# Loads of a chunk's inputs in seven parts instead of two

### What is the reference?

```python
# 1. a recurrence with a 40x40 state for each batch and head
for t in range(S):
    y[:, :, t] = einsum('bhd,bhde->bhe', r[t], state)
    Sa = einsum('bhde,bhe->bhd', state, a[t])
    state = state * w[t][..., None] - einsum('bhd,bhe->bhde', Sa, b[t])
    state = state + einsum('bhd,bhe->bhde', v[t], k[t])
# 2. mixing over the sequence (rank 32) and a wide layer
u = x + (x.T @ U @ V).T
x = u + maximum(u @ w_ch1, 0) @ w_ch2
# 3. four gated causal attention experts, head size 64, the two best by the gate
for e in range(4):
    a = softmax(causal(x @ wq[e] @ (x @ wk[e]).T / 8))
    out += weight_of(e) * (a @ (x @ wv[e]) @ wo[e])
```

### Which lines change?

EA is loaded in four parts of columns and LA in three. From chunk 4 on (EA) and chunk 2 on (LA), each part is issued after TensorE has filled a group of its own of the period: EA's with A2, B3, B1 and C2, LA's with A1, A3 and C3. For EA this is the period after the one whose `bk` issued the whole load, and for LA the period after the one whose o3 did. The consumers still wait for the whole of EA or LA (64 or 48 counts instead of 16). VT is as before.

```diff
+EA_PARTS = {"A2": (0, 4 * C), "B3": (4 * C, 8 * C), "B1": (8 * C, 8 * C + 3 * TOK // 2), "C2": (8 * C + 3 * TOK // 2, EA_COLS)}
+LA_PARTS = {"A1": (0, 4 * C), "A3": (4 * C, 8 * C), "C3": (8 * C, 12 * C)}
...
-            def load_ea(n):
-                sp.dma_start(at(EA, n)[:], t["ea"][n]).then_inc(ea_in[n % EA_DEPTH], 16)
-
-            def load_la(n):
-                sp.dma_start(at(LA, n)[:], t["la"][n]).then_inc(la_in[n % 2], 16)
+            def load_ea(n, *groups):
+                for lo, hi in (EA_PARTS[x] for x in groups or EA_PARTS):
+                    sp.dma_start(at(EA, n)[:, lo:hi], t["ea"][n][:, lo:hi]).then_inc(ea_in[n % EA_DEPTH], 16)
+
+            def load_la(n, *groups):
+                for lo, hi in (LA_PARTS[x] for x in groups or LA_PARTS):
+                    sp.dma_start(at(LA, n)[:, lo:hi], t["la"][n][:, lo:hi]).then_inc(la_in[n % 2], 16)
...
                 if what == "bk":
                     n = i + LEAD["bk"]
-                    if n + EA_DEPTH < N:
+                    if n == 0:
                         sp.wait_ge(scaled, n + 1)
                         sp.wait_ge(bk_made, 2 * n + 2)
                         load_ea(n + EA_DEPTH)
...
-                    if n + 2 < N:
-                        load_la(n + 2)
-                elif what == "xs":
+                if what in EA_PARTS and 1 <= i + LEAD["bk"] - 1 < N - EA_DEPTH:
+                    n = i + LEAD["bk"] - 1
+                    is_full(sp, what, i)
+                    sp.wait_ge(scaled, n + 1)
+                    sp.wait_ge(bk_made, 2 * n + 2)
+                    load_ea(n + EA_DEPTH, what)
+                if what in LA_PARTS and chunk_of("o3", i - 1) is not None and chunk_of("o3", i - 1) + 2 < N:
+                    n = chunk_of("o3", i - 1)
+                    is_full(sp, what, i)
+                    taken(sp, "o3", n)
+                    load_la(n + 2, what)
+                if what == "xs":
...
-                pool.wait_ge(ea_in[n % EA_DEPTH], 16 * (n // EA_DEPTH) + 16)
+                pool.wait_ge(ea_in[n % EA_DEPTH], 64 * (n // EA_DEPTH) + 64)
...
-                pe.wait_ge(la_in[n % 2], 16 * (n // 2) + 16)
+                pe.wait_ge(la_in[n % 2], 48 * (n // 2) + 48)
```

More of the change, by code:

```diff
@@ L739, in scan @@
                     dve.wait_ge(ended, n - 1)
-                dve.wait_ge(ea_in[n % EA_DEPTH], 16 * (n // EA_DEPTH) + 16)
+                dve.wait_ge(ea_in[n % EA_DEPTH], 64 * (n // EA_DEPTH) + 64)
                 nc.vector.tensor_tensor_scan(at(Pf, n)[:], ws(n), starts, 0.0, ALU.mult, ALU.add).then_inc(scanned, 1)
```

### What does the profiler show before the change?

One profiled execution on the slowest core, in us unless ns is written; L12 is line 12 of the kernel. 1 busy time (PEld: TensorE's weight loads), 2 busy tenths in 40 slices (PEclk: granted clock), 3 DMA queues, 4 the chain that ended last, 5 costly groups with the idle time before them and its releaser, 6 DMA issues. The chain is left out here.

```text
span 1102.0 us, 43333 instructions
## 1 busy us (share of the span) xinstructions
PE 979.4 (89%) x19008; PEld 711.1 (65%) x19008; DVE 581.6 (53%) x1405; ACT 362.4 (33%) x1114; POOL 264.2 (24%) x452
## 2 busy tenths in 40 slices
PE   3767876999999898899999898899999898999987
PEld 2666765566666776666666676666666777555566
DVE  5675665344435897444345977434345875210274
ACT  1332232232112455423122454422113354310165
POOL 3443443122222332122222423111222320000000
PEclk9898688899999899999999999999999898999989
DMA  8233334123412231211221322201110221000000
GB/s 245 77 96 91 89 93 117 43 85 83 121 45 55 83 102 49 59 49 48 65 66 49 90 79 70 60 26 51 60 49 24 52 57 41 21 1 1 0 14 25
DMA packets 61930, 69.71 MB, mean 63 GB/s; under 512 B 33584, under 2 KB 48816, under 8 KB 61744
## 3 DMA queue, kind: packets, MB, share of 16 engines
q1 hardware_dynamic: 61744, 66.94, 21.0%
HBM read 57.47 MB, written 7.86 MB: 59 GB/s over the span
## 5 line engine op out<-in xcount | busy, mean ns | idle before, releaser
L554 POOL TENSOR_TENSOR QI<-QT,masks 128x256 f32<-128x256 f32 x144 | 110.9, 770 | 369.0 <-DVE QT L735 368.7
L735 DVE STREAM_TRANSPOSE QT<-PB 128x256 f32<-128x256 f32 x192 | 83.9, 439 | 77.3 <-PE PB L1047 39.1
L1229 PE MATMUL PB<-uf,W 128*128 128x384 f32 x320 | 113.4, 500 | 0.7 <-issue 0.7
L619 ACT COPY TM<-PB 128x384 f32<-128x384 f32 x96 | 45.9, 478 | 206.5 <-DVE EW L870 118.0
L1261 PE MATMUL PB<-work,W 128*128 128x384 f32 x320 | 109.5, 493 | 0.0
L1006 PE MATMUL PB<-TM,QI 64*64 64x96 f32 x2304 | 88.6, 270 | 16.8 <-DVE UP L798 5.8
L1006 PEld LDWEIGHTS PB<-TM,QI 64*64 64x64 f32 x2304 | 61.7, 145 | 45.1 <-issue 30.4
L1229 PEld LDWEIGHTS PB<-uf,W 128*128 128x128 f32 x320 | 58.5, 191 | 47.2 <-issue 13.6
L571 POOL TENSOR_TENSOR BK<-EA,INV 128x160 f32<-128x160 f32 x96 | 50.2, 543 | 141.0 <-DVE INV L752 141.0
L1261 PEld LDWEIGHTS PB<-work,W 128*128 128x128 f32 x320 | 58.9, 190 | 37.4
L935 DVE TENSOR_SCALAR work<-PB 128x384 f32<-128x384 f32 x40 | 22.3, 558 | 108.2 <-PE PB L1236 54.2
(11 more groups left out here) (148 smaller groups left out, 2014.8 us busy)
## 6 DMA issues: line engine op xcount, KB each, us to landing
EA<-ea_dram SPq DMA_DIRECT2D x48, 498.0 KB, 3.7
LA<-la_dram SPq DMA_DIRECT2D x48, 384.0 KB, 3.4
VT<-vt_dram SPq DMA_DIRECT2D x48, 80.0 KB, 2.2
x_mid_dram<-XO SPq DMA_DIRECT2D x192, 20.0 KB, 1.9
xs<-x_mid_dram SPq DMA_DIRECT2D x24, 160.0 KB, 3.4
out_dram<-work SPq DMA_DIRECT2D x24, 160.0 KB, 2.2
W<-w_dram SPq DMA_DIRECT2D x7, 320.0 KB, 4.2
QX<-QO SPq DMA_DIRECT2D x96, 16.0 KB, 1.9
```

The lines of the kernel that those rows point to most:

```text
L554: nc.gpsimd.tensor_tensor(gt(QI[j][:]), gt(QT[j][:]), (eye if j == 1 else twice).unsqueeze(1).to_broadcast([P, 4, C]), ALU.add).then_inc(q ...
L735: freed(nc.vector.transpose(ug(QT[j]), pair(ps, 0, TM)[:, :, :, 0:C]), group, i)
L1229: mm = nc.tensor.matmul(b_[:, j, 0:HW], W1[:, f, lo:lo + P], uf[:, f, j * HW:(j + 1) * HW], start=(f == 0 and m % 2 == 0), stop=(f == 1 an ...
```

### How long did it take before?

| | before |
|---|---|
| time, median of 3 runs | 1097.08 us (1094.0 to 1101.86) |
| time of the profiled execution | 1103.9 us |
| its span | 1102.0 us |
| TensorE matmuls (PE) busy | 979.4 us (89%) |
| TensorE weight loads (PEld) busy | 711.1 us (65%) |
| VectorE (DVE) / ScalarE (ACT) / GpSimd (POOL) busy | 581.6 / 362.4 / 264.2 us |
| DMA share of 16 engines, all queues | 22.3% |
| EA: issues, KB each, us to landing | 48, 498.0, 3.7 |
| LA: issues, KB each, us to landing | 48, 384.0, 3.4 |
| VT: issues, KB each, us to landing | 48, 80.0, 2.2 |
| QX (a turn between partition halves): issues, KB each, us to landing | 96, 16.0, 1.9 |

### Did it help?

Change in run time: +3.1%.

The changed kernel takes 1129.56 us (median of 4 runs, 1129.34 to 1131.54), the kernel before 1099.47 us beside it (4 runs, 1094.0 to 1102.59). The ratio on record is 1.0306, 95% interval 1.0259 to 1.0354 (the two medians alone divide to 1.027): slower by about 30 us, where 1092 us was forecast with a range up to 1112.

What follows compares the result with a forecast made beforehand. TensorE was taken to bound the kernel: in short turns with VectorE and ScalarE plus issue gaps until 200 us, then over 93% busy until 960 us. 1097 - 18 + 13 = 1092 us, range 1075 to 1112.

Steps and rivals of the forecast that it cites:

- -18 us: First stage, 40 to 190 us: spreading the burst of LA, EA and VT returns two thirds of TensorE's 27 us issue gaps.
- +13 us: L1105 in attention: about 1.4 us wait for LA's last third in some 16 periods, few in mixing; 25 us, half absorbed.
- The one gap that the prediction took as its sign: First stage: the stall before L1047 ends at 107.85 us, after EA's issue at 101.96 us, read as held-up instruction supply.
- SyncE's additional issues find it idle: SyncE's queue: five more issues a period at an estimated 0.35 us each, while SyncE mostly waits.
- The last third lands 2.2 us after its issue: LA's last third in attention: about 2.2 us to landing, as VT's own, making 364.7 and a 1.3 us stall at L1105.
- The strongest way to a slower end, 1114 us: L1105 stalls count in full (+25 us) and first-stage gaps mostly stay (-8 us); slower by over 1% had chance 0.25.

### Why was the prediction wrong?

The change made the kernel about 30 us slower (1129.56 us against 1099.47) because TensorE now waits, at `attention` in group A3, for the last third of LA. That third is issued in the period just ahead, behind up to nine other issues of SyncE's queue. 13 such waits with 23.2 us stand in the trace, 10 of them with 19.5 us in the stretches where the recurrence is woven into attention; cut at the same work, these stretches are 26.2 us longer and the rest of the kernel is about as long as before. With all transfers kept and the wait for the last third moved to `outputs`, which alone needs it, the kernel took 1101.7 us against 1097.6 before.

The prediction added two terms, -18 us and +13 us, and came to 1092 us. Both were wrong, and either error alone would have turned the sign: with 26 us for the second term the sum is a loss of 8 us, with about nothing for the first a loss of 13.

1. *The new wait for LA's last third, 25 us of which half was to be absorbed (+13 us).* Place and cause were right. For the period it was worked out from, 1.3 us was forecast and 1.24 us measured. The total of 23.2 us agrees partly by luck: some 16 attention periods with 1.4 us each were forecast, and 10 with 1.95 us each came. The step that failed is the one that put half of it aside as absorbed. Cut at the same work, the three attention stretches went from 259.36 to 285.58 us. Idle time of TensorE rose by 12.9 us, so about 7 of the 19.5 us of waits in them were absorbed, but its matmuls took 13.3 us longer for the same work: the granted clock in these stretches fell from 0.90 to 0.94 down to 0.86 to 0.91. TensorE had stood idle up to 3.2 us at a time there. The clock has two levels, 1.2 and 2.4 GHz; time at the lower one summed to 72 us in these stretches against 38 before. Moving the wait alone gave busy time back to 228.38 us, exactly that of before, and the lower level back to 38 us. So the waits took the clock with them: 19.5 us of waits made these stretches 26.2 us longer, a third more than their own length.
2. *Two thirds of the 27 us in which TensorE stands with "issue" named in the first stage come back, as the burst of loads is spread (-18 us).* This step was wrong. The gaps from 40 to 190 us went from 27.1 to 24.1 us. With seven parts, but LA's last one issued three groups earlier so that no wait for it is left, the kernel took 1098.02 us against 1094.99: no gain at all. The reading "instruction supply" was right, "stuck behind the loads' burst" mostly wrong. With only 16 columns of EA and LA loaded, the gaps were still 22.9 us; with that done in the first stage alone they were 20.4 us and the kernel gained 4 to 5 us (1091.56 against 1095.93). The gaps stand at one remainder of 256 in TensorE's instruction count, each ends 1.2 to 1.6 us after a 16 KB packet of instructions has arrived, and with 128 instructions put ahead they stand at other matmuls and at the same remainder. The one gap that the prediction took as its sign, 2.79 us long and some microseconds behind a load, stands at the same place in the count (4546) with 16 columns loaded, 1.96 us long.
3. *SyncE's additional issues find it idle.* Wrong for the place that counts: in the woven attention the last third went out up to 5.2 us after C3 was filled, behind four stores (3.56 us in the longest wait), QX (1.41 us and its waits for VectorE) and VT (0.59 us). With the part's wait for C3 removed and its place kept, the kernel took 1126.74 us with 23.6 us of waits; issued ahead of QX it took 1098.1 us, against 1094.99 before, with 3.1 us.
4. *The last third lands 2.2 us after its issue.* It was 2.5 us in the median. With 8 KB in place of 128 KB as the last part, the waits were still 19.3 us and the time 1120.79 us.
5. *The strongest way to a slower end, 1114 us,* had the right mechanism (waits in full) and still held 8 us of gain in the first stage, and none of the slower clock.

What remains open: the two profiled executions differ by 25.5 us and the medians by 30.1; the kernel before scatters from 1087.6 to 1103.2 us over all its runs, with its lowest times at high granted clocks (1087.62 us at 0.967), and its profiled execution of 1103.9 us is at the slow end. What makes a refill of instructions this slow was not tried. Whether the 4 to 5 us gained with 16 columns are the gaps, which were 4 to 7 us shorter in those two traces, was not shown.

### What carries over to other kernels?

When a load is cut up to smooth the traffic, write down for the last part who waits for it and what the issuing queue does just ahead of it. The whole of LA, 384 KB issued a period early, was never waited for; the late parts had been issued 2.7 us at most before TensorE wanted them, and 8 KB were about as late as 128 KB. Let each consumer wait for the parts that it reads, not for the whole. Before crediting a gap to traffic, take the bytes away and look whether the gap goes; if it stands at the same remainder of 256 in the engine's instruction count and ends just behind an instruction packet, it is supply. A short wait in a nearly full TensorE should be counted in full, and then some for the clock.

### What did the runs show of the hardware?

- TensorE's issue gaps of 1 to 3.1 us in a stage with short matmuls (51 to 54 matmuls and weight loads per us) all stand at one remainder (193 to 195) modulo 256 in its instruction count, in all twelve kernels with a trace, with or without load traffic. In the kernel before, each ends 1.2 to 1.6 us after an instruction packet of 16 KB has arrived. From 200 us on, where the packets follow each other at about 6.8 us instead of 4.8, no issue gap of 1 us and more stands at this remainder.
- The granted clock of the stretches with waits was lower: 49 to 72 us at the lower level in four kernels that waited for LA, 24 to 41 us in eight that waited 3.1 us at most, for the same matmuls. The single waits were 0.3 to 3.2 us long.
- Four 20 KB stores held SyncE's queue 3.56 us and the two 16 KB transfers of QX 1.3 to 2.2 us, while a whole load of EA (498 KB) held it 0.33 us in most cases: what costs the queue is not the bytes.
